# Retention attention, a gated MLP and top-2 experts: expert tiles from a table loop to eight fixed jobs

## The diff under test

- **Fixed jobs.** Each expert has exactly five row tiles (`TE = 5`, 640 rows), so the loops are unrolled with constant addresses. For rows beyond 640 a loop over overflow tiles, behind everything, runs `n_over` times; all engines read that number at the end.
- **Up-projection turned round.** w1 is stationary, the tokens move: part 0 has three tiles (384 columns), part 1 two (256). For each of 8 blocks of 128 hidden features `up(e, part, f)` is 12 matmuls into one of three banks. The result is the hidden block with features on partitions, as `down` wants it; `turn_h` is gone. ScalarE applies Relu (hi), VectorE makes lo in one instruction.
- **Order per expert.** 8 blocks of part 0, 8 of part 1, five `down`s (two banks, in turn), in each the turn of an x tile of the next expert halfway.
- **Weights.** One copy of each expert's w1 and w2 instead of two slots. w1 still has a staging buffer. w2 is loaded in four pieces onto the bytes of w2_lo, after the former expert's last `down` (`yc_ready`).
- **Slots filled in advance.** In chunk 0 POOL writes a padding row into all 640 slots of the 8 regions (8 DMAs), before it zeroes the result; `y_copy(0, 2)` waits for them. The padding writes behind an expert's rows move behind the w2 load of expert 2.
- **Expert 0 ahead.** `filled` counts the rows of five chunks, in the last chunk. Expert 0's rows of the last chunk are put behind slot 384 (`er_last`, `room`), so its first three tiles are whole before the last scatter. Their `turn_x` stand in the last w_out tile; `turn_y`, `logits` and `positions` of the last chunk stand between the blocks of expert 0's part 0.
- **Buffers.** Three `row_in`, three `y_out`; the overflow tables are made by VectorE between blocks of expert 1.

The core of the diff (the router passes `er_last` in place of the region starts; the overflow loop's bodies are left out):

```diff
+TE = 5
+FULL = TE * P
+HA, HB = 3 * P, 2 * P
...
+            def load_rows(e, t):
+                n = TE * e + t
+                if n >= 3:
+                    sp.wait_ge(xt_ready, n - 2)
+                    sp.wait_ge(meta_ready, n - 2)
+                at = e * REGION + P * t
+                sp.dma_start(row_in[n % 3][:, :], rows[at:at + P, :]).then_inc(row_dma[n % 3], 16)
 
             sp.wait_ge(val_ready, FB * NCH)
             load_w1(0)
+            for i in range(2 * TJ):
+                sp.wait_ge(scattered[i], 16 * (NCH - 1))
+            for t in range(3):
+                load_rows(0, t)
             load_w2(0)
+            sp.wait_ge(w1_lo_ready, KB)
+            load_w1(1)
...
+            for e in range(E):
+                if e + 1 < E:
+                    for t in range(3, TE):
+                        load_rows(e + 1, t)
+                if e + 2 < E:
+                    sp.wait_ge(w1_lo_ready, KB * (e + 2))
+                    load_w1(e + 2)
+                    for t in range(3):
+                        load_rows(e + 2, t)
+                if e + 1 < E:
+                    sp.wait_ge(yc_ready, TE * (e + 1))
+                    load_w2(e + 1)
...
+            def up(e, part, f, ks=range(KB)):
...
+                    if n >= 3:
+                        pe.wait_ge(ht_lo_ready, n - 2)
...
+                for k in ks:
+                    mm = mm3(HID[n % 3][:, 0:width], w1_hi[:, k, w], w1_lo[:, k, w], xh[:, k, :], xl[:, k, :],
+                             k == 0, k == KB - 1)
...
+            c = NCH - 1
+            mlp(c, c - 1, turn_first=True)
+            up(0, 0, 0, range(2))
+            turn_y(c, 2)
+            up(0, 0, 0, range(2, KB))
+            logits(c, 2)
+            for f in range(1, EB):
+                up(0, 0, f)
+                if f == 4:
+                    positions(c)
+            down(0, 0)
+            counts()
+            down(0, 1)
+            down(0, 2)
+            turn_x(0, 3)
+            turn_x(0, 4)
+            for f in range(EB):
+                up(0, 1, f)
+                if f in (2, 4, 6):
+                    turn_x(1, f // 2 - 1)
+            for t in range(3, TE):
+                down(0, t, lambda: turn_x(1, t))
+            for e in range(1, E):
+                for part in range(2):
+                    for f in range(EB):
+                        up(e, part, f)
+                for t in range(TE):
+                    down(e, t, (lambda: turn_x(e + 1, t)) if e + 1 < E else None)
...
             def y_copy(c, j):
+                if j == 2 and isinstance(c, int) and c == 0:
+                    for e in range(E):
+                        act.wait_ge(prefilled[e], 16)
...
+            yT_copy(c, 2)
+            router(c, 0)
+            w2_round(0, 2)
+            relu(0, 0, 0)
+            router(c, 1)
+            w2_round(0, 3)
+            router(c, 2)
+            for f in range(1, EB):
+                relu(0, 0, f)
+            for t in range(2):
+                y_weigh(0, t)
+            xt_round(0, 3)
+            y_weigh(0, 2)
+            xt_round(0, 4)
...
+            for e in range(1, E):
+                for part in range(2):
+                    for f in range(EB):
+                        relu(e, part, f)
+                        if (part, f) in ((0, 2), (0, 4), (0, 6), (1, 0)):
+                            w2_round(e, (EB * part + f) // 2 - 1)
...
+            router(c, 0, at, er_last)
+            w2_rest(0, 2)
+            router(c, 1, at, er_last)
+            relu_rest(0, 0, 0)
+            for step in (2, 3):
+                router(c, step, at, er_last)
+            w2_rest(0, 3)
+            router(c, 4, at, er_last)
+            relu_rest(0, 0, 1)
+            relu_rest(0, 0, 2)
+            router(c, 5, at, er_last)
+            for f in range(3, EB):
+                relu_rest(0, 0, f)
...
+            for e in range(E):
+                pool.dma_start(rows[e * REGION:e * REGION + FULL, :].rearrange("(n p) c -> p n c", p=P),
+                               yt[:, 2, :].rearrange("p (a c) -> p a c", a=1).to_broadcast([P, TE, ROW])
+                               ).then_inc(prefilled[e], 16)
```

More of the change, by code:

```diff
@@ L211, in program @@
         since = c.place("since", [P, TAB])
[L212 to L220, removed]
+        tab = c.place("tab", [P, TAB, 2], I32)
+        T_ROW, T_EXP = range(2)
+        over = c.place("over", [P, 8], I32)
         const_in = {t: sem(f"{t}_in") for t in ("k_decay", "q_decay", "cst", "decay")}
@@ L653, in _ @@
             mlp(0, None)
-            with pe.Fori(0, NCH - 1) as c:
+            with pe.Fori(0, NCH - 2) as c:
                 mlp(c + 1, c)
-            turn_y(NCH - 1, 2)
-            logits(NCH - 1, 2)
-            positions(NCH - 1)
-            pe.wait_ge(router_step, LINKS * NCH)
-            pe.matmul(bank[5][:, 0:E], cst[:, C_ONE:C_ONE + P], msum[:, :], start=True, stop=True
-                      ).then_inc(count_ready, 1)
-            XT, HID, HT, YC = bank[0], bank[1:3], bank[3:5], bank[5]
@@ L808, in mlp @@
                 y_copy(c, 0)
-                if first:
-                    x_round(1)
-                else:
-                    with act.If(prev < NCH - 2):
-                        x_round(prev + 2)
-                    with act.If(prev > NCH - 3):
-                        expert_round(0, 0, 4, 1)
+                if not last:
+                    x_round(1 if first else prev + 2)
                 yT_copy(c, 0)
+                if last:
+                    for k in range(KB):
+                        w1_round(0, k)
@@ L1082, in _ @@
             mlp(0, None)
-            with dve.Fori(0, NCH - 1) as c:
+            with dve.Fori(0, NCH - 2) as c:
                 mlp(c + 1, c)
-            at = [0]
-            c = NCH - 1
-            for step in range(6):
-                router(c, step, at)
-            def relu(i):
-                dve.wait_ge(ht_ready, 2 * i)
-                for n in range(2):
-                    dve.wait_ge(hid_ready, 2 * i + n + 1)
-                    dve.tensor_scalar(hid[:, 512 * n:512 * n + 512], bank[1 + n][:, :], 0.0, None, ALU.max
-                                      ).then_inc(relu_ready, 1)
@@ new lines, in _ @@
+            mlp(c, c - 1, last=True)
+            dve.wait_ge(fill_ready, 1)
+            dve.tensor_scalar(room[:, 0:1], bank[0][:, 0:1], -1.0, float(HA), ALU.mult, ALU.add
+                              ).then_inc(room_step, 1)
+            dve.tensor_copy(er_last[:, 1:E], cst[:, C_ER + 1:C_ER + E])
+            dve.wait_ge(room_step, 1)
+            dve.tensor_scalar(er_last[:, 0:1], room[:, 0:1], 0.0, None, ALU.max).then_inc(room_step, 1)
+            dve.wait_ge(room_step, 2)
+            for k in range(KB):
+                w1_rest(0, k)
@@ L1129, in _ @@
+            for t in range(3, TE):
+                xt_rest(1, t)
+                meta(1, t)
             steps = [0]
```

684 lines of the change are left out of this document (387 added, 297 removed).

## The computation

```python
# 1: decayed attention without softmax, per head
ret = (q @ k.T) / sqrt(64) * Dmat          # Dmat[i, j] = gamma_h ** (i - j) for i >= j, else 0
x = concat_heads(ret @ v)                  # 2304 x 512
# 2: gated MLP, d_ff = 1536
x = (sigmoid(x @ w_gate) * (x @ w_val)) @ w_out
# 3: top-2 of 8 experts, F = 1024
noisy = x @ w_gate + log1p(exp(x @ w_noise)) * noise
top2, top2_w = two largest per token, softmax over the two
for e in range(8):
    for k in range(2):
        mask = top2[:, k] == e
        out[mask] += top2_w[mask, k, None] * (relu(x[mask] @ w1[e]) @ w2[e])
```

## Baseline

| | |
|---|---|
| median of three runs | 1128.42 us |
| span of the profiled execution | 1126.7 us |
| the profiled execution's own time | not given apart from the runs |
| mean granted TensorE clock | 0.986 of full |
| busy: TensorE, VectorE, ScalarE, POOL | 97%, 40%, 28%, 13% |
| row tiles of experts | 40 |

### One profiled run, no edit

One profiled execution on the slowest core, in us unless ns is written; L12 is line 12 of the kernel. 1 busy time (PEld: TensorE's weight loads), 2 busy tenths in 40 slices (PEclk: granted clock), 3 DMA queues, 4 the chain that ended last, 5 costly groups with the idle time before them and its releaser, 6 DMA issues.

```text
span 1126.7 us, 21356 instructions
## 1 busy us (share of the span) xinstructions
PE 1093.3 (97%) x6106; PEld 963.1 (85%) x6107; DVE 449.7 (40%) x1060; ACT 310.6 (28%) x501; POOL 150.1 (13%) x108
## 2 busy tenths in 40 slices
PE   8999999999999999999995999999999999999994
PEld 7999998999989989989974888888888888888883
DVE  5886431320411311313337336363635435363331
ACT  0112331421422423314243114241424123141211
POOL 2324400020110200200202111111111111111111
PEclk9999999999999999999996999999999999999998
DMA  9895640020010110100274525244443626222221
GB/s 310 277 314 179 224 129 1 1 86 0 19 65 0 47 37 0 56 28 0 70 280 162 185 43 169 65 117 116 112 121 62 171 39 194 45 39 44 40 46 19
DMA packets 50773, 110.12 MB, mean 98 GB/s; under 512 B 5760, under 2 KB 10112, under 8 KB 50752
## 3 DMA queue, kind: packets, MB, share of 16 engines
q1 hardware_dynamic: 37040, 73.86, 19.9%
q0 software_dynamic: 11408, 31.27, 12.3%
q10 hardware_dynamic: 2304, 4.72, 1.1%
HBM read 78.02 MB, written 31.81 MB: 97 GB/s over the span
## 4 chain that ended last, share of the span: by engine, by line
PE 95%; DMA 1%; DVE 1%; issue 1%; ACT 0%; POOL 0%; DVEq 0%; SPq 0%; ACTq 0%; POOLq 0%
PE bank L479 26%; PE bank L481 26%; PE bank L480 26%; PE bank L499 3%; PE bank L688 3%; PE bank L528 2%; PE bank L669 2%; PE bank L570 1%; PE bank L541 1%; PE bank L512 1%; PE bank L501 1%; PE bank L562 1%; DMA xT_scratch<-xo 1%; PE bank L584 0%; DVE e_w L880 0%
## 5 line engine op out<-in xcount | busy, mean ns | idle before, releaser
L880 DVE TENSOR_TENSOR h_raw<-bank,sig 128x384 f32<-128x384 f32 x72 | 40.1, 557 | 279.5 <-PE bank L481 279.5
L479 PE MATMUL bank<-e_w,xt_hi 128*128 (+1 forms) x320 | 131.6, 411 | 2.3 <-DVE xt_lo L880 1.5
L479 PE MATMUL bank<-e_w,ht_hi 128*128 x320 | 129.9, 406 | 1.3 <-DVE ht_lo L880 1.3
L480 PE MATMUL bank<-e_w,xt_hi 128*128 (+1 forms) x320 | 127.5, 398 | 0.0
L481 PE MATMUL bank<-e_w,xt_lo 128*128 (+1 forms) x320 | 127.2, 398 | 0.0
L481 PE MATMUL bank<-e_w,ht_lo 128*128 x320 | 126.6, 396 | 0.0
L480 PE MATMUL bank<-e_w,ht_hi 128*128 x320 | 126.4, 395 | 0.0
L1256 POOL DMA_INDIRECT result<-y_out,idx x40 | 62.1, 1552 | 448.2 <-ACT y_out L848 376.4
L880 DVE TENSOR_TENSOR ht_lo<-bank,ht_hi 128x512 fp32r<-128x512 f32 x80 | 51.6, 685 | 128.6 <-ACT ht_hi L841 128.5
L1096 DVE TENSOR_SCALAR hid<-bank 128x512 f32<-128x512 f32 x80 | 54.7, 691 | 108.2 <-issue 90.9
L479 PE MATMUL bank<-x_hi,wg_hi 128*128 128x384 f32 x288 | 97.7, 339 | 0.0
(11 more groups left out here) (153 smaller groups left out, 1840.7 us busy)
## 6 DMA issues: line engine op xcount, KB each, us to landing
w_in<-w SPq DMA_DIRECT2D x32, 1024.0 KB, 8.1
row_in<-rows_scratch SPq DMA_DIRECT2D x41, 258.0 KB
result<-zeros POOLq DMA_DIRECT2D x1, 4864.0 KB, 23.3
q_in<-qT SPq DMA_DIRECT2D x16, 288.0 KB, 3.3
k_in<-kT SPq DMA_DIRECT2D x16, 288.0 KB, 4.3
xT_scratch<-xo ACTq DMA_DIRECT2D x16, 288.0 KB, 5.0
x_raw<-xT_scratch SPq DMA_DIRECT2D x6, 768.0 KB, 4.4
kn_in<-kn SPq DMA_DIRECT2D x16, 256.0 KB, 5.7
```

The source lines that it names most:

```text
L479: pe.matmul(o, a_hi, b_hi, start=first, stop=False)
L480: pe.matmul(o, a_hi, b_lo, start=False, stop=False)
L880: return dve.tensor_tensor(o, a, b, op)
```

## Forecast, written ahead of the run

TensorE, busy 97% of the span, was taken to bound the kernel. Its end moves 42.7 us earlier: 1126.7 - 42.7 + 0.5 (overflow count) + 1.7 (surroundings) = 1086.2 us, range 1072 to 1107.

## On the chip

The kernel now needs 3.8% less time.

The changed kernel takes 1083.63 us (median of four, 1082.67 to 1092.02) against 1128.27 in the same runs: a ratio of 0.9616, 95% interval 0.9588 to 0.9644. Forecast were 1086.2 us and a range of 1072 to 1107. The profiled execution has a span of 1081.9 us.

What follows compares the result with a forecast made beforehand.

Steps and rivals of the forecast that it cites:

- half clock in expert 0, time lost: Expert 0, behind the 3.1 us stall: one half-speed spell 6.8 us long, 3.4 us lost.
- The up-projection's balance: Up phase of each expert: 28.1 us after against 28.0 before, with 256-column matmuls at 0.120; no gain, no loss.
- The weight-load rival: Up-projection's 256-column matmuls: load not hidden, some 0.22 us each, +77 us, 1163 in all; chance 0.06.
- The turns: Expert tiles: the hidden tile's turns vanish, 40 x 0.87 = 35 us; the turns of x stay at 0.44.
- Cover: Up-projection slots: relu, difference and w2 pieces fit beside the matmuls, costed at nothing; uncovered, some 1.2 us in each slot.
- Late w2: Load of w2: first 0.5 MB takes 9 us and ScalarE holds the relus, 21 us in all, so 1107; chance 0.10.
- drain-bound slots: Narrow up slots: drains set the pace, 0.5 us on 8 slots of 8 experts, 32 us, 1118; chance 0.08.
- the rival that the passage keeps its 25.7 us: From last chunk into expert tiles: nothing gained, through a late prefill or more half-speed spells, 1105; chance 0.12.
- The 1.0 for the tables: Expert 1: making the overflow tables fills VectorE in slots 0 to 5 almost wholly, costing 1.0 us.
- The prefill: Chunk 0: 10.6 MB of padding rows land near 181 us and cost nothing; 5 to 10 us if other loads slow.
- The passage: From last chunk into the expert tiles: expert 0's step-by-step schedule with its stalls, ending at 662.6 us before the clock's 3.4.
- The tail: Behind the last add: every engine also reads the overflow count, 0.5 us more.

Runs made afterwards that it cites:

- narrow_128: The changed kernel with part 1 of experts 1 to 7 running each weight block over twice 128 columns instead of once 256; 1154.9 us, a single run.
- two_banks: The changed kernel with two banks instead of three for the up-projection's blocks; 1092.3 us.
- turns_back: The changed kernel with eight transposes of a constant, without drains, ahead of each down tile of experts 1 to 7; 1116.8 us.
- router_first: The changed kernel with the last two w2 pieces of expert 0 moved from between the router steps to behind its relus 4 and 5; 1082.7 us.
- turns_in: The changed kernel with the turns of x tiles 3 and 4 of expert 0 moved halfway into its second and third down tile; 1080.1 us.
- all_three: The changed kernel with chunk 1's x rounded later, expert 0's last w2 pieces behind relus 4 and 5, and x turns 3 and 4 inside down tiles; 1073.39 us.

## Review

### Why the prediction was right, point by point

| step | foretold | measured |
|---|---|---|
| 256-column matmul | 0.120 | 0.120 |
| up phase of an expert | 28.1 | 28.17 |
| down matmul | 0.2305 | 0.228 |
| expert 1 to 6, each | 58.0 | 57.78 |
| expert 7 | 55.8 | 55.4 |
| overflow tables in expert 1 | 1.0 | 0.0 |
| prefill in chunk 0 | 0 | 1.5 (chunk 0: 1.9) |
| end of w_out to the end of the logits (L) | 3.5 | 3.6 |
| L to the first down tile | 21.5 | 21.0 |
| of it the stall in slot 4 | 3.1 | 2.6 |
| turns 3 and 4 of x with their stalls | 4.3 | 4.1 |
| half clock in expert 0, time lost | 3.4 | 1.7 |
| expert 0 in all | 76.6 | 74.0 |
| behind the last matmul | 13.7 | 14.4 |

Added up: the part ahead of expert 0 is 2.1 longer (chunk 0, and 0.3 of start), expert 0 2.6 shorter, experts 1 to 6 1.3, the tables 1.0, expert 7 0.4, the tail 0.7 longer: -2.5, which is the distance from 1086.2 to 1083.6. That the total is so close is luck in part: single terms were off by up to 2.6 us and cancel, and the half clock, 1.7 us here, took up to 6.5 in other kernels with the same expert 0.

**The up-projection's balance** held, and so did the reason: a line through 384 and 512 columns above a floor given by the router's logits. The weight-load rival is out by narrow_128, far beyond the width used. The Trainium skill's rule that a load overlaps running matmuls only where the row groups differ ("TensorE: Matmul & The Clock Gate", Part 3, The mechanism) does not hold for these loads: 128 columns with a load on all rows every 0.112 us. The same section of the Trainium skill also lets a load into a background weight buffer be pulled ahead, and that would fit. The Trainium skill's N/2.4 + 2.5 (same page, Back-to-back issue gap) gives an estimate of 109 ns at 256; the trace has 120, so the line through the rows was the better guide.

**The turns** held: 0.89 us each when put back. **Cover** held: no TensorE wait from expert 1 on; w2's pieces land in 7.3 us in the median and only one of 32 kept ScalarE waiting, for 0.4 us in expert 1. Late w2 and drain-bound slots are both out, and so is the rival that the passage keeps its 25.7 us: it takes 16.2. The 1.0 for the tables was mis-sized: nothing, as the third bank took it up (in two_banks expert 1 is 1.5 longer than the experts behind it).

**The prefill** is the step that failed: "nothing", argued from the first engine that waits for the prefill itself. The 5 to 10 us for slower loads stood beside it without asking which load, and who waits for it. The prefill itself was quicker than foretold, landed at 161.4 and not near 181, but a load of 0.8 MB issued at 160.4 us, beside the zeroing that now ran until 179.4, took 14.5 us, and ScalarE, in order, held the router's tile behind it. That is 1.5 us, more where the clock falls there: in turns_back chunk 0 is 5.4 over the kernel before.

**The passage** was right in place and size. What I took as 3.4 us of half clock was 1.7, and not behind the 3.1 us stall but at the turns. Over the five profiled kernels with these slots and turns unchanged, expert 0 took 74.0, 78.4, 74.1, 78.4 and 74.0 us, and half clock took 1.7 to 6.5 us of them. The 3.4 lie in that range, but the value in one profile means little.

**The tail** was 0.7 longer than foretold. The last rows of the chain:

```profile
1063.76 4.95 DMA result<-y_out,idx
1068.71 0.03 issue
1068.73 0.02 POOLq L1411
1068.75 0.74 issue
1069.50 1.55 POOL result L1405
```

The last add waits for the add before it: an add comes every 5.74 us, and without turns of x a tile takes 5.44. TensorE never waits for this, and it isn't what makes the tail longer: the last add starts 1.77 us behind the last matmul's end (1067.73), where it was 1.75 (1113.48 to 1115.23). What is longer stands behind it. The add lands in 4.85 us for 4.66, and POOL then reads the overflow count before its last instructions, 1.08 us for 0.33: 0.75 for the 0.5 foretold. The remaining 0.2 is only the end of the last matmul, taken by its record before and by its distance after.

### What to carry to other kernels

Where an operand must be turned for the next product, ask first which side can be stationary: the columns are the same and the turn is gone, as long as a matmul stays longer than its weight load. When a large transfer is put into a quiet stretch, look for every small load issued beside it, or beside a transfer that it pushes back, and for what stands behind the instruction that waits for that load. Price a stall on TensorE with the clock it may cost, and judge a small mend by its stretch of the trace, since medians here move by as much for other reasons.

### What the runs showed that I had not expected

- A float32r matmul with its own full weight load takes 0.112, 0.120, 0.173 and 0.227 us for 128, 256, 384 and 512 columns. The first is the load's pace.
- The same three stalls of 2.6, 1.5 and 1.4 us came with 3.4 to 13.6 us of half clock in the five traces that have them unchanged. Without stalls over 1.2 us in expert 0 the clock stayed full there in both profiled runs. That stalls are the cause is supported by this, not shown: router_first and turns_in each kept one group and had no spell either, and the mean clock of all_three's other runs, which have no trace, goes down to 0.993 from 0.995.
- A 768 KB load took 14.5 us while the zeroing of 4.9 MB was under way, pushed back by 10.6 MB of prefill; behind 4.2 MB of prefill, with the zeroing over after 3 us, it took 6.0, and with the zeroing over before it 4.5.
